# Attention and two MLPs on one core: GpSimd's split part moved between a tile's normalisation and the next threshold

### Which function is being tuned?

```python
def _attn_ref(q, k, v, tau):
    scale = 1.0 / np.sqrt(q.shape[-1])
    scores = scale * np.matmul(q, k.transpose(0, 1, 3, 2))
    thresh = np.max(scores, axis=-1, keepdims=True) - tau
    scores = np.where(scores >= thresh, scores, -1000000000.0)
    scores = scores - np.max(scores, axis=-1, keepdims=True)
    attn = np.exp(scores)
    attn = attn / (np.sum(attn, axis=-1, keepdims=True) + 1e-09)
    return np.matmul(attn, v).astype(np.float32)
def _moe_ref(x, w_in, w_out):
    h = x @ w_in
    neg = h <= -1.0
    pos = h >= 1.0
    g = np.where(pos, h, np.where(neg, 0.0, (h + 1.0) ** 2 / 4.0))
    return g @ w_out
def _moe2_ref(x, w_in, w_out, g_ln):
    h = x @ w_in
    e = np.exp(h - np.max(h, axis=-1, keepdims=True))
    solu = h * (e / (np.sum(e, axis=-1, keepdims=True) + 1e-09))
    mu = np.mean(solu, axis=-1, keepdims=True)
    var = np.mean((solu - mu) ** 2, axis=-1, keepdims=True)
    return ((solu - mu) / np.sqrt(var + 1e-06) * g_ln) @ w_out
# out = _moe2_ref(_moe_ref(attention, heads side by side))
```

### What does the change do?

In each slot GpSimd does its split part after the tile's normalisation and ahead of the threshold of the tile three further on, instead of after that threshold. The same holds for the four x parts at the end of attention. The instructions and their waits are the same; two pieces of code become local functions that are called in another order.

```diff
                         m = TILES * e + j - BODY
+                        def next_threshold():
+                            if tile_lives(d, m) and tile_lives(d, m + NORM_LAG):
+                                threshold(d, m + NORM_LAG)
+
+                        def split_part():
+                            if not isinstance(d, int) or d < BODIES1:
+                                if j < 3:
+                                    q_part(d, e, j)
+                                elif j < 6:
+                                    if not is_first(d, e):
+                                        k_part(d, e, j - 3)
+                                else:
+                                    w1_part(d, e, j - 6)
+                            elif e == 1 and j < KT:
+                                x0_part(j)
+
                         if tile_lives(d, m):
                             normalise(d, m)
-                            if tile_lives(d, m + NORM_LAG):
-                                threshold(d, m + NORM_LAG)
-                        if not isinstance(d, int) or d < BODIES1:
-                            if j < 3:
-                                q_part(d, e, j)
-                            elif j < 6:
-                                if not is_first(d, e):
-                                    k_part(d, e, j - 3)
-                            else:
-                                w1_part(d, e, j - 6)
-                        elif e == 1 and j < KT:
-                            x0_part(j)
+                        split_part()
+                        next_threshold()
```

### What did one profiled run look like?

How to read it: one execution, slowest core, us unless ns; L and a number is a source line. 1 busy time by engine, 2 the same in 40 slices (tenths; PEclk the granted TensorE clock), 3 DMA queues, 4 the chain that set the end, 5 groups by cost and what they waited for, 6 DMA issues and landing times.

```text
span 965.8 us, 19985 instructions
## 1 busy us (share of the span) xinstructions
PE 928.5 (96%) x6400; PEld 825.1 (85%) x6400; DVE 514.1 (53%) x1177; ACT 433.2 (45%) x826; POOL 496.3 (51%) x777
## 2 busy tenths in 40 slices
PE   5899999999999999999999999999999999999998
PEld 4677777777777689999999999999999888888886
DVE  6888888888888745323232323233243644444443
ACT  4777777777777644323233323233333422232221
POOL 6787877777776568432423333333384333333330
PEclk9999999999999999999999999999999999999999
DMA  5444443344432200000010100010033111111101
GB/s 141 108 101 127 120 131 109 106 122 131 119 110 72 82 13 26 25 26 25 4 48 1 50 0 24 24 46 24 0 112 109 43 48 44 47 51 43 43 22 34
DMA packets 62646, 60.67 MB, mean 63 GB/s; under 512 B 13328, under 2 KB 54288, under 8 KB 62608
## 3 DMA queue, kind: packets, MB, share of 16 engines
q1 hardware_dynamic: 51152, 46.02, 17.5%
q10 hardware_dynamic: 11456, 14.16, 4.4%
HBM read 36.18 MB, written 14.16 MB: 52 GB/s over the span
## 4 chain that ended last, share of the span: by engine, by line
PE 73%; issue 10%; DVE 8%; POOL 6%; POOLq 1%; ACT 1%; DMA 0%; DVEq 0%; ACTq 0%; SPq 0%
PE rows_ps L1167 21%; PE rows_ps L1223 10%; PE turn_a L1187 5%; PE turn_b L1187 5%; PE bank_d L1187 5%; PE bank_c L1187 5%; PE bank_d L1245 5%; PE bank_c L1245 5%; DVE row_max L658 5%; PE rows_ps L1119 3%; POOL probs L468 3%; PE turn_a L1082 3%; PE bank_d L1102 2%; POOL thresh L461 1%; DVE probs L664 1%
## 5 line engine op out<-in xcount | busy, mean ns | idle before, releaser
L430 POOL TENSOR_TENSOR act_l<-gate,act_h 128x288 fp32r<-128x288 f32 x128 | 103.3, 807 | 223.8 <-ACT act_h L945 223.8
L725 DVE TENSOR_TENSOR gate<-rows_ps,half_relu 128x288 f32<-128x288 f32 x128 | 58.6, 458 | 264.3 <-ACT half_relu L941 264.3
L1167 PE MATMUL rows_ps<-x_h,wi_h 128*128 128x288 f32 x512 | 151.7, 296 | 0.0
L1167 PE MATMUL rows_ps<-x_h,wi_l 128*128 128x288 f32 x512 | 151.2, 295 | 0.0
L1167 PE MATMUL rows_ps<-x_l,wi_h 128*128 128x288 f32 x512 | 150.5, 294 | 0.0
L664 DVE SCALAR_TENSOR_TENSOR probs<-rows_ps,thresh,probs 128x576 f32<-128x576 f32 x144 | 117.5, 816 | 37.9 <-POOL thresh L461 35.4
L945 ACT ACTIVATE act_h<-gate 128x288 fp32r<-128x288 f32 x128 | 57.0, 445 | 154.0 <-PE bank_d L1187 89.9
L854 ACT ACTIVATE probs<-rows_ps,row_max 128x576 f32<-128x576 f32 x144 | 107.0, 743 | 39.9 <-DVE row_max L658 24.1
L1119 PE MATMUL rows_ps<-k_t,q_t 128*128 128x288 f32 x640 | 114.7, 313 | 3.0 <-DVE q_t L646 1.8
L941 ACT ACTIVATE half_relu<-rows_ps,halves 128x288 f32<-128x288 f32 x128 | 64.0, 500 | 119.0 <-PE rows_ps L1167 118.7
L1082 PE MATMUL turn_a<-ident,probs 128*128 128x128 f32 x576 | 90.7, 280 | 23.1 <-POOL probs L468 21.0
(11 more groups left out here) (137 smaller groups left out, 2094.0 us busy)
## 6 DMA issues: line engine op xcount, KB each, us to landing
q_t<-q_t SPq DMA_DIRECT2D x30, 320.0 KB, 4.4
stage<-in_moe_w_in SPq DMA_DIRECT2D x24, 256.0 KB, 3.1
x_raw<-x_scratch SPq DMA_DIRECT2D x8, 576.0 KB, 4.0
x_scratch<-x_sb ACTq DMA_DIRECT2D x8, 576.0 KB, 3.1
q_raw<-in_q SPq DMA_DIRECT2D x16, 256.0 KB, 2.7
k_raw<-in_k SPq DMA_DIRECT2D x16, 256.0 KB, 2.7
v_raw<-in_v SPq DMA_DIRECT2D x16, 256.0 KB, 2.8
wo_raw<-in_moe_w_out SPq DMA_DIRECT2D x8, 512.0 KB, 4.8
```

The costliest lines, as they stand in the source:

```text
L430: pool.tensor_tensor(dst, src, rounded.bitcast(F32), ALU.subtract).then_inc(done, 1)
L1167: ins = pe.matmul(rows_ps[:, 0, m % 2, 0:CH], w[:, t, P * f:P * f + P], x[:, e, t, :], start=(i == 0), stop=(i == len(jobs) - 1))
```

### How long did it take before?

| What | Value |
|---|---|
| median of 3 runs | 967.85 us (967.43 to 967.98) |
| the profiled execution's own time | 967.7 us |
| its span in the trace | 965.8 us |
| TensorE busy | 928.5 us, 96% |
| VectorE busy | 514.1 us, 53% |
| GpSimd busy | 496.3 us, 51% |
| ScalarE busy | 433.2 us, 45% |
| attention: first and last threshold start | 14.9 and 330.6 us |
| VectorE busy in 220 to 260 us | 34.25 of 40 us |
| GpSimd busy in 220 to 260 us | 31.58 of 40 us |
| TensorE busy in 220 to 260 us | 37.71 of 40 us |

### Did it help?

About level: a run takes 0.25% less time than it did.

The changed kernel takes 965.26 us (median of 10 runs, 964.59 to 966.41), the kernel before 967.77 us (10 runs); the ratio is 0.9975, interval 0.9965 to 0.9984. The profiled execution took 964.68 us, its span is 962.8 us in place of 965.8.

What follows compares the result with a forecast made beforehand. Two loops of nearly equal length were taken to pace attention, the VectorE loop with a hidden port wait at the eps instruction. Sum: 967.85 - 2.5 (gap) - 1.5 (small waits) + 1.5 (x parts), about 965.4 us, range 956 to 971.

Steps and rivals of the forecast that it cites:

- The thresholds come no earlier by the new order itself: Attention: GpSimd still runs one normalisation and one split between thresholds, so VectorE's mask, waiting 32.0 us in all, gains nothing.
- The stretched eps addition is a wait for a port that GpSimd holds, and it sets the pace: VectorE's 128x2 eps instruction takes 0.55 us against about 0.16, ending with GpSimd's normalisation; the maximum follows at once.
- The split stands there in place of the normalisation and holds the port as long: After the change a split runs beside the eps instruction and ends at the same time, so its wait stays.
- The gap between the two instructions of the high part is worth about 2.5 us: In 2 of 9 pairs, 16 in all, eps may slip between, saving 0.35 us each, up to 5 us, half counted.
- Four x parts ahead of the threshold cost 1 to 2 us: End of attention: four thresholds stand behind a split of x that needs ScalarE's copy, costing 1 to 2 us.
- Small waits of VectorE for TensorE give back 1 to 2 us: Attention: small waits of VectorE for TensorE give back 1 to 2 us, entered in the sum as 1.5.
- The picture of two loops of nearly equal length: Attention, about 4.5 us a pair: VectorE's threshold-to-maximum loop and GpSimd's split and normalisation with TensorE's turn and score hold pace.
- The strongest way to the other side: Split ahead of threshold waits for data or holds port 0.07 us longer per pair: 971 us; slower by over 0.2%: 0.21.

### Why was the prediction right in its total, and where it was not?

The forecast was 965.4 us with a range of 956 to 971; 965.26 us were measured. Its main steps held. One gain came out about twice as large as forecast and one cost was missing, and the two nearly cancelled, so the closeness of the total is in part luck. The main cause of the measured time is this. VectorE's order of work held the pace in most of the nine tile pairs of a loop body, and TensorE's wait for the normalisation was mostly off the path, so that 28 us less of it bought 2.5 us. The new order shortened the body from 40.01 to 39.43 us in two ways: the 128x2 eps addition slips through at the border between two short GpSimd instructions (about 0.35 us a body), and TensorE, which ended last in two pairs, holds those up less (0.47 us). The start of each loop body got 0.24 us longer. This makes some 4 us over attention, and 1.4 us were given back at its end.

- **The thresholds come no earlier by the new order itself: right.** Between two thresholds GpSimd still runs one normalisation and one split. VectorE's wait for the threshold went from 32.0 to 38.6 us while TensorE's for the normalisation fell from 44.3 to 16.5 us, and only 2.5 us of time came of it.
- **The stretched eps addition is a wait for a port that GpSimd holds, and it sets the pace: right.** In many pairs it took 0.53 to 0.55 us in place of 0.16 and ended with GpSimd's normalisation, after the change with GpSimd's split. With a reduction of the same 128x2 elements in its place (eps left out) it took 0.14 us, the kernel before fell from 968.4 to 960.8 us and the changed one to 957.2 us. These runs show a wait for GpSimd's instruction to end; that a port is what is waited for, no trace names. The Trainium skill, page "SBUF — State Buffer", section "SBUF: two separate sides", states that VectorE and GpSimd share a port pair as an exclusive lock held for the whole instruction. The trace agrees in these numbers. By "Advanced Engine Details and Errata" of the Trainium skill, section "VectorE Performance Modes", a tensor_scalar instruction (such as the addition) can take the mode that uses both ports and a tensor_reduce cannot, which fits 0.53 and 0.14 us.
- **The split stands there in place of the normalisation and holds the port as long: right.** In a pair with a low part the addition ended at 207.62 us and the split at 207.59; an x part of 0.80 us even stretched one addition to 0.81 us.
- **The gap between the two instructions of the high part is worth about 2.5 us: right in size.** With the high part as one instruction in both orders the bodies are 39.22 and 39.10 us, and the new order is worth 0.12 us a body in place of 0.58, which is 0.46 less. Of this 0.09 is another interval of the kernel before, whose threshold starts later behind the maximum for a reason that stayed unexplained; 0.37 us are left, 2.6 us in seven bodies. The trace of the changed kernel gives nearly the same: the two intervals of a body with such a gap are 2.51 and 2.60 us, where those with a nearly equally long split (0.87 us for 0.89) without one are 2.71 to 2.72, together 0.33 us.
- **Four x parts ahead of the threshold cost 1 to 2 us: right.** With them alone put back the kernel took 963.7 us (ratio 0.9955 in place of 0.9975), and the stretch of four thresholds 9.10 us in place of 10.54.
- **Small waits of VectorE for TensorE give back 1 to 2 us: too small.** The mis-sized term was TensorE's. In the kernel before, two of the nine intervals that a body has from the second threshold of a pair to the next pair's first ended with TensorE: 2.90 and 2.86 us. The first is 2.72 after the change, 0.18 less. The second holds a split of 0.73 us in the kernel before, and in the changed kernel an interval with a split of that length takes 2.57 us: 0.29 less. (It measured 2.60: it now holds a high part, longer but with a gap, and VectorE's maximum still waits 0.16 us for TensorE there.) Together this is 0.47 us a body, or 3.3 us in seven. For the first interval it was shown with half of that tile's score matmuls left out: 2.90 fell to 2.70 us. For the second it is read from the trace alone, where VectorE's maximum waits 0.16 us for the scores.
- **A cost that the sum did not have: the loop border.** The normalisation that opens a body now follows a threshold of 0.27 us, where a split of 0.73 us stood, and starts 0.24 us late with "issue" as the reason (the profile shows nothing that it waited for), 1.5 us in six bodies. It reads like the loop's own bookkeeping no longer hidden under a longer instruction; this was not tried. The parts together make 0.33 + 0.47 + 0.09 - 0.24 = 0.65 us a body, where 0.09 is the unexplained interval; 0.58 were measured, and the other 0.07 have no name.
- **The picture of two loops of nearly equal length: wrong.** With the port wait taken away the order was forecast to be worth 6 us in place of 2.5, and it was worth 3.6 (960.8 to 957.2 us). TensorE is not just behind in every pair: with the addition it ends last in two of nine in the kernel before and has room in the rest. With the reduction VectorE's maximum waits for its scores in four of nine there and in three in the changed kernel, and both kernels gained less from the reduction than expected.
- **The strongest way to the other side, a split that holds the port 0.07 us longer in every pair: it did not happen.** The intervals with the low part of Q or K (0.87 us) are 2.71 to 2.72 us in the changed kernel and 2.70 us in the kernel before, where TensorE does not end last. Its 971 us also do not follow exactly from the terms: 5 us more than the forecast is 970.4.

The rows of one loop border of the changed kernel, timeline of GpSimd, show the late start:

```profile
216.94 0.27 POOL L461 TENSOR_SCALAR thresh<-row_max,tau_pos 128x1 f32<-128x1 f32 x1 [0.89 <-DVE row_max L664]
...
217.45 0.75 POOL L468 TENSOR_SCALAR probs<-probs,row_inv 128x576 f32<-128x576 f32 x1 [0.24 <-issue]
...
218.16 0.89 POOL L427 TENSOR_SCALAR q_s<-q_raw 128x320 fp32r<-128x320 f32 x2
...
219.03 0.27 POOL L461 TENSOR_SCALAR thresh<-row_max,tau_pos 128x1 f32<-128x1 f32 x1
```

### What carries over to other kernels?

A large wait that a reordering removes is worth only what it adds to the loop that ends last: compare the period of the loop body, interval by interval, not the total of waits. A tiny instruction that takes three times its shortest time is worth a look, since here 0.4 us of waiting for GpSimd in a 128x2 addition cost more (7.6 us, with eps left out) than the reordering of 0.9 us splits gained. When a variant changes an instruction's length along with the thing under test, run it in both orders, as the one alone can point the wrong way.

### What did the runs show of the hardware?

One GpSimd instruction over 128x640 elements took 0.74 us where two of 128x320 took 0.89 us together. Making one of two, in four places of a body, made the kernel before 5.4 us faster (963.14 against 968.54 us), more than twice what the change brought. A VectorE addition of 128x2 elements that started some 0.1 us before the border between two GpSimd instructions took its shortest time, 0.16 us, in 12 of 14 cases, though the second instruction followed at once; inside one long instruction it waited for the end (0.39 us). So it did not have to wait for GpSimd to run out of work. A VectorE reduction of the same 128x2 elements took 0.14 to 0.16 us wherever it stood.
